# Attention's first and last pair: transposes in another order and other banks, another order of the load queue, and the first queries issued by ScalarE

**Profiler page.** One profiled execution on the slowest core, in us unless ns is written; L12 is line 12 of the kernel. 1 busy time (PEld: TensorE's weight loads), 2 busy tenths in 40 slices (PEclk: granted clock), 3 DMA queues, 4 the chain that ended last, 5 costly groups with the idle time before them and its releaser, 6 DMA issues.

```text
span 754.5 us, 12514 instructions
## 1 busy us (share of the span) xinstructions
PE 745.1 (99%) x4618; PEld 630.1 (84%) x4618; DVE 352.7 (47%) x706; ACT 232.5 (31%) x569; POOL 208.7 (28%) x170
## 2 busy tenths in 40 slices
PE   7999999999999999999999999999999999999998
PEld 5777777798988989898988898888888888888898
DVE  4776788755646465565676734212230330222030
ACT  5887888833232323323113011200200110020020
POOL 0344455663434344444360098000000000000000
PEclk9999999999999999999999999999999999999999
DMA  6576766430202001020227460001000100100010
GB/s 204 181 214 202 215 212 199 137 110 1 42 0 35 7 13 30 0 42 0 42 83 228 92 223 2 1 0 56 0 0 0 56 0 0 56 0 0 0 56 29
DMA packets 67573, 52.22 MB, mean 69 GB/s; under 512 B 41808, under 2 KB 54480, under 8 KB 67024
## 3 DMA queue, kind: packets, MB, share of 16 engines
q1 hardware_dynamic: 67536, 51.73, 23.5%
HBM read 42.21 MB, written 9.51 MB: 69 GB/s over the span
## 4 chain that ended last, share of the span: by engine, by line
PE 95%; DMA 1%; DVE 1%; SPq 1%; issue 1%; ACT 0%; DVEq 0%; ACTq 0%
PE PS L456 79%; PE PS L526 6%; PE PS L497 5%; PE PS L543 3%; PE PS L558 3%; DMA SPREAD<-inverse 1%; DVE UL L941 0%; PE PS L581 0%; SPq L323 0%; ACT PR L1015 0%; SPq L316 0%; DVE NMAX L718 0%; ACT PT L1025 0%; SPq L343 0%; SPq L322 0%
## 5 line engine op out<-in xcount | busy, mean ns | idle before, releaser
L1109 ACT ACTIVATE HH<-PS 128x512 fp32r<-128x512 f32 (+1 forms) x60 | 33.3, 555 | 250.0 <-PE PS L456 250.0
L456 PE MATMUL PS<-UH,C_HI 128*128 128x512 f32 (+1 forms) x240 | 88.5, 369 | 0.1
L456 PE MATMUL PS<-UH,C_LO 128*128 128x512 f32 (+1 forms) x240 | 88.4, 368 | 0.0
L456 PE MATMUL PS<-HH,C_LO 128*128 128x512 f32 (+1 forms) x240 | 88.4, 368 | 0.0
L456 PE MATMUL PS<-UL,C_HI 128*128 128x512 f32 (+1 forms) x240 | 88.4, 368 | 0.0
L456 PE MATMUL PS<-HH,C_HI 128*128 128x512 f32 (+1 forms) x240 | 88.4, 368 | 0.0
L1015 ACT ACTIVATE PR<-PS,NMAX 128x256 f32<-128x256 f32 (+3 forms) x144 | 74.9, 533 | 14.8 <-DVE NMAX L718 13.1
L980 DVE SCALAR_TENSOR_TENSOR HL_FRONT<-PS,HH 128x512 fp32r<-128x512 f32 (+1 forms) x50 | 31.9, 638 | 92.4 <-ACT HH L1109 92.4
L456 PE MATMUL PS<-HL_FRONT,C_HI 128*128 128x512 f32 (+1 forms) x200 | 73.7, 368 | 0.0
L1119 POOL TENSOR_TENSOR K2L<-RB,K2H 128x384 fp32r<-128x384 f32 x48 | 49.2, 1025 | 77.6 <-ACT K2H L1069 77.6
L718 DVE TENSOR_REDUCE NMAX<-PS 128x1 f32<-128x256 f32 (+3 forms) x144 | 61.8, 484 | 16.8 <-PE PS L497 16.2
(11 more groups left out here) (102 smaller groups left out, 1425.3 us busy)
## 6 DMA issues: line engine op xcount, KB each, us to landing
KR<-in_kT SPq DMA_DIRECT2D x15, 576.0 KB, 5.8
C_RAW<-in_w_c SPq DMA_DIRECT2D x4, 1536.0 KB, 10.2
QR<-in_qT SPq DMA_DIRECT2D x15, 320.0 KB, 3.8
SPREAD<-inverse SPq DMA_DIRECT2D x32, 144.0 KB, 3.4
VB<-in_v SPq DMA_DIRECT2D x16, 256.0 KB, 2.7
out<-XU SPq DMA_DIRECT2D x4, 1024.0 KB, 3.9
xt<-TURNED SPq DMA_DIRECT2D x60, 64.0 KB, 2.0
WKR_RAW<-in_w_kr SPq DMA_DIRECT2D x8, 384.0 KB, 4.7
```

The costliest lines, as they stand in the source:

```text
L456: last = nc.tensor.matmul(o, a, b, start=start and i == 0, stop=stop and i == n - 1)
L1109: nc.scalar.activation(HH[:, f, 0:width], PS[:, f % 3, 0:width], ACT.Relu).then_inc(h_hi, 1)
```

**Old kernel.**

| what | value |
|---|---|
| median of three executions | 753.93 us (753.37 to 755.84) |
| the profiled execution's own time, its span | 756.28 us, 754.5 us |
| PE, PEld busy | 745.1 us (99%), 630.1 us (84%) |
| DVE, ACT, POOL busy | 352.7 us (47%), 232.5 us (31%), 208.7 us (28%) |
| chain that ended last, by engine | PE 95%, DMA 1%, DVE 1% |
| KR loads | 15 of 576.0 KB, 5.8 us from issue to landing |
| IDF load (identity matrix) | 64.0 KB, 6.5 us from issue to landing |

**Computes.**

```python
def _attn_ref(q, k, v):                       # (4, 8, 576, 64)
    scores = scale * np.matmul(q, k.transpose(0, 1, 3, 2))
    mask = block_i >= block_j                 # blocks of 64
    scores = np.where(mask, scores, -1000000000.0)
    scores = scores - np.max(scores, axis=-1, keepdims=True)
    attn = np.exp(scores)
    attn = attn / (np.sum(attn, axis=-1, keepdims=True) + 1e-09)
    return np.matmul(attn, v)
...
x = attn_out.transpose(0, 2, 1, 3).reshape(B, S, H * D)
xk = mu_k * x + (1.0 - mu_k) * x_prev
xr = mu_r * x + (1.0 - mu_r) * x_prev
k = np.maximum(xk @ w_k, 0.0)
x = 1.0 / (1.0 + np.exp(-(xr @ w_r))) * (k * k @ w_v)
...
h = np.maximum(x.transpose(0, 2, 1) @ w_tok1, 0.0) @ w_tok2
u = x + h.transpose(0, 2, 1)
out = u + np.maximum(u @ w_ch1, 0.0) @ w_ch2
```

**Change tried.** The first pair transposes SMALL, THREES and FOURS as soon as their exponentials are there and has banks of its own; VectorE copies its SMALL group before the inverse sums. The last pair transposes SMALL, EIGHTS, SIXES, SEVENS in this order into banks that nothing else holds. Keys lie in memory as one order in full and the other cut by two blocks (512 KB for a pair), and the first pair's keys come in four loads. The first pair's three query loads are issued by ScalarE. The queue issues values and queries ahead of the inverses. GpSimd scales the second pair's queries. The wait for the expert layer's weights is divided into two, and its mixing factors come with the identity matrix.

```diff
+SHORT = S - 2 * BLOCK
...
-TURNED_BANK = (4, 3, 5, 5, 4, 3, 7)
+TURNED_BANK, LAST_BANK, FIRST_BANK = (4, 3, 5, 5, 4, 3, 7), (4, 3, 5, 0, 1, 2, 7), (4, 5, 3, 4, 5, 7, 7)
+LAST_TURNS = (SMALL, EIGHTS, SIXES, SEVENS)
+FIRST_TURNS = (SMALL, THREES, FOURS, INVERSE, EIGHTS, SEVENS, SIXES)
...
-        KR = at("KR", P3, [2, 2, S])
+        KR = at("KR", P3, [2, S + SHORT])
...
+        CONST = at("CONST", o + 1536, [P + 2 * CD])
+        IDF, MU = CONST[:, 0:P], CONST[:, P:P + 2 * CD].rearrange("p (z c) -> p z c", z=2)
...
         def turn_count(it, s, g):
+            if isinstance(it, int) and it * 2 + s == 0:
+                return FIRST_TURNS.index(g)
+            if isinstance(it, int) and it * 2 + s == PAIRS - 1 and g > INVERSE:
+                return it * 14 + 7 * s + 3 + LAST_TURNS.index(g)
             return it * 14 + 7 * s + g
...
+        def turned_bank_of(it, s, g):
+
+            pair = it * 2 + s if isinstance(it, int) else None
+            return {0: FIRST_BANK, PAIRS - 1: LAST_BANK}.get(pair, TURNED_BANK)[g]
...
-                    sp.wait_ge(first_q, 3 + s)
+                    sp.wait_ge(second_q if s else first_q, 1 if s else 3)
                 sp.dma_start(QR[:, s, :, :], qT[pair]).then_inc(q_in[s], 16)
...
-            sp.dma_start(KR[:, 0, :, 0:4 * BLOCK], kT[0][:, :, 0:4 * BLOCK]).then_inc(first_key, 16)
-            sp.dma_start(QR[:, 0, EARLY, :], qT[0][:, EARLY, :]).then_inc(first_query, 16)
-            sp.dma_start(KR[:, 0, :, 4 * BLOCK:6 * BLOCK], kT[0][:, :, 4 * BLOCK:6 * BLOCK]).then_inc(second_key, 16)
-            sp.dma_start(QR[:, 0, MIDDLE, :], qT[0][:, MIDDLE, :]).then_inc(second_query, 16)
-            sp.dma_start(KR[:, 0, :, 6 * BLOCK:S], kT[0][:, :, 6 * BLOCK:S]).then_inc(k_in[0], 16)
-            sp.dma_start(QR[:, 0, LATE, :], qT[0][:, LATE, :]).then_inc(q_in[0], 16)
+            sp.dma_start(KR[:, 0, 0:4 * BLOCK], kT[0][:, 0:4 * BLOCK]).then_inc(first_key, 16)
+            sp.dma_start(KR[:, 0, S:S + 6 * BLOCK], kT[0][:, S:S + 6 * BLOCK]).then_inc(second_key, 16)
+            sp.dma_start(KR[:, 0, 4 * BLOCK:S], kT[0][:, 4 * BLOCK:S]).then_inc(k_in[0], 16)
+            sp.dma_start(KR[:, 0, S + 6 * BLOCK:S + SHORT], kT[0][:, S + 6 * BLOCK:S + SHORT]).then_inc(last_key, 16)
             queries(0, 1)
             keys(0, 1)
-            sp.dma_start(IDF[:, :], const).then_inc(const_in, 16)
+            sp.dma_start(CONST[:, :], const).then_inc(const_in, 16)
             values(0, 0)
             queries(1, 0)
+            keys(1, 0)
             queries(1, 1)
-            keys(1, 0)
             for n in range(PAIRS):
-                inverses_out(*divmod(n, 2))
                 if n + 1 < PAIRS:
                     values(*divmod(n + 1, 2))
                 if n + 4 < PAIRS:
                     queries(*divmod(n + 4, 2))
+                inverses_out(*divmod(n, 2))
...
-                if n == 3:
-                    sp.dma_start(MU[:, 0, :], mu_k.rearrange("(c p) -> p c", p=P), allow_slow_non_contiguous=True).then_inc(mu_in, 16)
-                    sp.dma_start(MU[:, 1, :], mu_r.rearrange("(c p) -> p c", p=P), allow_slow_non_contiguous=True).then_inc(mu_in, 16)
...
                     if pair == 1:
-                        pe.wait_ge(first_q, 4)
+                        pe.wait_ge(second_q, 1)
...
                     pe.wait_ge(k_in[0], 16)
+                    pe.wait_ge(last_key, 16)
                     pe.wait_ge(first_q, 3)
...
-                    if pair:
+                    if pair == 1:
+                        pe.wait_ge(pt_act, kept_by_act(0, 0, INVERSE))
+                    elif pair:
                         pe.wait_ge(pt_dve, kept_by_dve(*prior, SMALL))
...
+                        keys = KR[rows, s, (0 if swapped else S) + lo:(0 if swapped else S) + hi]
                         last = nc.tensor.matmul(PS[DH * h:DH * h + DH, bank + c, at0:at0 + hi - lo], QS[rows, s, j + c, :],
-                                                KR[rows, s, swapped, lo:hi], start=True, stop=True)
+                                                keys, start=True, stop=True)
...
-                if g == THREES:
-                    pe.wait_ge(exp_done, raised(it, s, 5 if pair else 8) + E_FREE)
-                    if pair:
-                        pe.wait_ge(pt_act, kept_by_act(*prior, SIXES))
+                if pair == 0:
+                    pe.wait_ge(exp_done, {SMALL: 4, THREES: 6, FOURS: 6}.get(g, 9) + E_FREE)
+                    if g == INVERSE:
+                        pe.wait_ge(rinv_done, 1)
+                    elif g == SEVENS:
+                        pe.wait_ge(pt_act, kept_by_act(0, 0, THREES))
+                    elif g == SIXES:
+                        pe.wait_ge(pt_act, kept_by_act(0, 0, FOURS))
+                    elif g == EIGHTS:
+                        pe.wait_ge(pt_dve, kept_by_dve(0, 0, SMALL))
+                elif g == THREES:
+                    pe.wait_ge(exp_done, raised(it, s, 5) + E_FREE)
+                    pe.wait_ge(pt_act, kept_by_act(*prior, SEVENS if pair == 1 else SIXES))
                 elif g == FOURS:
                     pe.wait_ge(exp_done, raised(it, s, 8) + E_FREE)
                 elif g == INVERSE:
                     pe.wait_ge(rinv_done, pair + 1)
-                    if pair:
-                        pe.wait_ge(pt_act, kept_by_act(*prior, SEVENS))
-                elif g == SEVENS:
-                    pe.wait_ge(exp_done, raised(it, s, 7) + E_FREE)
-                    pe.wait_ge(pt_act, kept_by_act(it, s, INVERSE))
-                elif g == SIXES:
-                    pe.wait_ge(pt_act, kept_by_act(it, s, THREES))
-                elif g == SMALL:
-                    pe.wait_ge(pt_act, kept_by_act(it, s, FOURS))
+                    pe.wait_ge(pt_act, kept_by_act(*prior, SEVENS))
+                elif g in (SEVENS, SIXES, SMALL):
+                    pe.wait_ge(exp_done, raised(it, s, 8) + E_FREE)
+                    if pair < PAIRS - 1:
+                        pe.wait_ge(pt_act, kept_by_act(it, s, {SEVENS: INVERSE, SIXES: THREES, SMALL: FOURS}[g]))
                 else:
                     pe.wait_ge(x_back_done, pair + XB_FREE)
                 for n, (j, b) in enumerate(GROUPS[g]):
                     first = POFF[j] + P * b
-                    last = nc.tensor.matmul(PS[:, TURNED_BANK[g], P * n:P * n + P], PR[:, first:first + P],
+                    last = nc.tensor.matmul(PS[:, turned_bank_of(it, s, g), P * n:P * n + P], PR[:, first:first + P],
                                             IDF[:, :], is_transpose=True, start=True, stop=True)
                 last.then_inc(t_ready, 1)
...
             def step(it, s, more):
 
-                for g in (THREES, FOURS, INVERSE):
+                first = it * 2 + s == 0
+                for g in FIRST_TURNS[0:3] if first else (THREES, FOURS, INVERSE):
                     turn(it, s, g)
                 for j in SCORES[0:6] if more else ():
                     scores(*ahead(it, s, 1), j)
-                for g in (SEVENS, SIXES, SMALL, EIGHTS):
+                for g in FIRST_TURNS[3:7] if first else (SEVENS, SIXES, SMALL, EIGHTS) if more else LAST_TURNS:
                     turn(it, s, g)
                 for j in SCORES[6:9] if more else ():
                     scores(*ahead(it, s, 1), j)
...
-            pe.wait_ge(wb_hi, 2 * (PAIRS // 2))
-            pe.wait_ge(wb_lo, 2 * (PAIRS // 2))
+            pe.wait_ge(wb_hi, 2 * (PAIRS // 2) - 1)
+            pe.wait_ge(wb_lo, 2 * (PAIRS // 2) - 1)
             with pe.Fori(0, TILES) as t:
                 pe.wait_ge(x_hi, t * 8 + CD)
...
+                pe.wait_ge(wb_hi, 2 * (PAIRS // 2))
+                pe.wait_ge(wb_lo, 2 * (PAIRS // 2))
                 pe.wait_ge(gated, t * 3 + G_FREE)
...
             def step(it, s, before, more, chunk):
+
+                early = (SMALL,) if not before else ()
+                for g in early:
+                    keep_turned(it, s, g)
                 inverse_sums(it, s)
                 if before:
                     keep_front(*before)
@@ -802,7 +826,7 @@
...
-                for g in BY_DVE:
+                for g in BY_DVE[len(early):]:
                     keep_turned(it, s, g)
...
-                if j == 2:
+                if j == 4:
                     dve.wait_ge(q_in[0], 16)
                     nc.vector.tensor_scalar(QS[:, 0, LATE, :], QR[:, 0, LATE, :], DH ** -0.5, None, ALU.mult).then_inc(first_q, 1)
-                if j == 5:
-                    dve.wait_ge(q_in[1], 16)
-                    nc.vector.tensor_scalar(QS[:, 1, :, :], QR[:, 1, :, :], DH ** -0.5, None, ALU.mult).then_inc(first_q, 1)
...
-                act.wait_ge(t_ready, turn_count(it, s, GROUP_OF[j]) - 6 + T_FREE)
+                if isinstance(it, int) and it * 2 + s == 1:
+                    act.wait_ge(t_ready, FIRST_TURNS.index(GROUP_OF[j]) + 1 + T_FREE)
+                else:
+                    act.wait_ge(t_ready, it * 14 + 7 * s + GROUP_OF[j] - 6 + T_FREE)
...
```

(53 more changed lines are left out.)

**Forecast.** TensorE was taken to set the time nearly everywhere, with gains only at the first pair, first write-back and last pair: 1.2 + 1.1 + 0.3 + 0.6 + 1.2 = 4.4 us, so 753.9 becomes 749.5 us, range 746.8 to 752.3.

**Outcome.** Change in run time: -0.73%.

The changed kernel took 751.24 us (median of 11 executions, 750.01 to 753.24). Beside them the kernel before took 756.7 us (11 executions, 753.37 to 759.36). The ratio is 0.9927, with a 95% interval of 0.9909 to 0.9944, or about 5.5 us of 756.7. The profiled execution took 751.24 us with a span of 749.5 us, 5.0 us under the span before.

The account below looks back on a forecast made before the run.

Parts of the forecast that it names:

- The last pair: At the last pair's transposes: separate banks end the 0.9 us bank wait, the 0.70 us copy of SMALL is hidden; 1.2 us.
- The divided wait for the expert layer's weights: At the expert layer's weights: dividing the wait meets no wait of TensorE, so it gains 0.
- The order of the first pair's transposes: First pair: SMALL, THREES and FOURS transposes fill TensorE's idle gap, INVERSE still waits; 1.2 us net.
- The clock: Behind the first pair's gap: some 3.5 us near half speed cost about 1.7 us, of which 1.1 us is won.
- The loads at the start: At the start: earlier keys and queries add 0.3 us, because the warm-up runs until 4.9 us.
- The write-back: Around the first write-back: inverses leave after values and queries are issued, shortening the way back; 0.6 us of a 1.0 us XU wait.

**Why the prediction was right, and where its steps were not.**

**The outcome.** I forecast 749.5 us, 4.4 us less than the first three executions of the kernel before. The measured ratio of 0.9927 is about 5.5 us, and the changed kernel took 751.24 us, against 756.7 us for the kernel before measured beside it. The main cause is that TensorE no longer stands idle at the two ends of attention: the traces of both kernels put attention's end at 154.95 us before and 149.91 us after, and those 5.04 us are the whole difference of the spans (754.5 and 749.5 us). Of them 3.46 us were won by the time the last pair's transposes begin, and 1.58 us in the last pair itself. About 1.2 us of the 3.46 us are a fall of the clock that the traced execution of the kernel before had and many of its executions have not.

The mechanism at the two ends was the one forecast. That the sum came so near is partly luck: the last pair brought more than its term, the divided wait, priced at nothing, was needed to keep that, the gain counted at the write-back did not appear, and the terms of the clock and of the loads change from execution to execution.

**The last pair: right, slightly small.** I counted 1.2 us for separate banks and the early copy of the transposed group SMALL. With its old order and banks put back alone, the last pair took 7.33 us again instead of 5.75 us, so the step is worth 1.58 us in the trace. That is the 0.9 us wait for a bank and the 0.70 us copy together, which I had discounted. Banks and order were not put back one by one.

**The divided wait for the expert layer's weights: wrong.** I counted 0, because the kernel before shows no wait of TensorE there. That reads a wait list as if the schedule around it stood still. The last weight piece that GpSimd prepares, WV_LO, in the kernel before and in the changed one:

```profile
152.93 1.27 POOL L1119 TENSOR_TENSOR WV_LO<-WV_RAW,WV_HI 128x512 fp32r<-128x512 f32 x1
```

```profile
150.45 1.29 POOL L1145 TENSOR_TENSOR WV_LO<-WV_RAW,WV_HI 128x512 fp32r<-128x512 f32 x1
```

Before, it ended at 154.20 us, only 0.75 us ahead of the end of attention, so a larger gain than that was bound to meet it unless the piece itself moved. It did move, by 2.46 us to 151.74 us, but attention moved by 5.04 us to 149.91 us. With the wait put back in one piece, TensorE stood still for 1.8 us and the ratio rose from 0.9927 to 0.997. The division is no gain on top; without it the gain of the last pair would have been turned into a new wait. Little slack is left in the first half of the divided wait too. Its last piece, WKR_LO, ended at 149.06 us in the changed kernel, 0.85 us ahead of the end of attention, and in the trace with the first pair's old order and seven matmuls in its gap TensorE stood for 0.55 us at it.

**The order of the first pair's transposes: right in kind, larger at first and then mostly spent.** I counted 1.2 us, and thought that the transpose of the inverse sums (INVERSE) would still hold TensorE ahead of the second pair's scores. It does not: the change puts INVERSE behind the first six of these scores, and TensorE goes from twelve transposes straight to them. The lead over the kernel before grew from 0.8 to 2.6 us between the first maxima and the second pair's scores. But TensorE then came to the third pair's scores ahead of the first pair's write-back (the inverses go out to memory, come back, and VectorE multiplies the result by them into XU), and the lead shrank from 4.0 to 3.1 us around a stop of 0.61 us for XU. With the old order put back alone, and the clock at full speed in the traced execution, the second pair's scores began 1.29 us later and the last pair only 0.38 us later. In these traces, most of what the order won was lost again to that wait. By the ratios (0.9956 with the old order, 0.9927 without) order and clock together are worth about 2.2 us, near the 2.3 us that I counted for both; the intervals overlap, so that sum is not shown.

**The clock: right in kind, but not in every execution.** I counted 1.1 us as if the clock fell in every execution. In the profiled execution of the kernel before it fell to 0.50 behind a 1.93 us gap, the lower of the two levels of 2.4 and 1.2 GHz, and the second pair's first scores took 2.62 us instead of the 1.41 us after. But of 32 later executions of that kernel 20 had a mean granted clock under 1.0, and 12 did not (the mean does not say where it fell; in the traced execution it was behind the gap). With the old order of the first pair put back, four of seven had it; with seven matmuls more in the gap, none of seven; in the changed kernel, none of eleven; in the three other runs that have no gap of that length, none of eighteen. In the run with the old order the executions with a fall have a median of 753.02 us and those without 751.57 us, 1.45 us less. By an estimate from these numbers the filled gap is worth about 20/32 of that on the mean, 0.9 us. As a time this was not shown: filling the gap moved the median from 752.85 to 752.22 us, within the intervals. Nor is 1.45 us the price everywhere: with the weights' wait in one piece, four executions with a fall have a median of 755.24 us and the eight without 752.46 us, 2.8 us apart. The Trainium skill, page "TensorE: Matmul & The Clock Gate", section "What's actually happening", says that the gate follows how busy the array has been of late, and that its watch runs on freely, so that the point of change moves from run to run. These counts agree with that.

**The loads at the start: not shown.** I counted 0.3 us, and the changed kernel's trace has the first maxima 0.8 us earlier than the kernel before. But six traces of kernels with the new loads have them between 6.12 and 7.26 us, and the trace with the last pair's old order has them at 7.26 us, as in the kernel before. So a single pair of traces cannot price this step. With the three query loads given back to SyncE alone, the kernel took 750.4 us (ratio 0.9919), so issuing them from ScalarE won nothing that was measured. The shorter key loads and the quicker issues from SyncE (0.39 to 0.43 us each instead of 0.55 to 0.69 us) were not undone by themselves.

**The write-back: the way back is shorter, but the counted wait was not there.** I counted 0.6 us of a 1.0 us wait for XU won around the first write-back, because values and queries no longer stand between the store of the inverses and the loads of the spread rows. The two waits that make up this 1.0 us end at 34.45 and 70.32 us, and at the first write-back the kernel before has none. In the changed kernel both are gone, but TensorE now stops for 0.61 us at the first write-back, where it arrives sooner, and for 1.03 us at 102.02 us: 1.6 us in total. The new queue order itself does what I said: with the old one put back alone, the way from store to use took 8.16 us instead of 7.47 us, and the stop at the first write-back 1.31 us instead of 0.61 us. That run's median is 753.52 us, and its traced execution took 751.69 us with attention ending 0.45 us later than in the changed kernel; what made the other executions slower stays open.

**What cannot be said.** The ratios of the runs with the first pair's order (0.9956), the last pair (0.9954) or the queue's order (0.995) undone have intervals of about 0.0017 to either side, which touch or overlap the changed kernel's 0.9909 to 0.9944. Their shares above rest on the traces, one execution each, and the starts of these differ by up to 1.1 us. The shares do not add up, since the divided wait is worth something only because the rest is there. GpSimd's scaling of the second pair's queries, the shorter keys and the mixing factors' new load were not undone by themselves.

**What to carry to other kernels.**

A wait that the profile does not show now can be the next one: before pricing a relaxed wait at zero, read when its releaser ends and compare that with where the change will move the waiter. In these runs a gap of almost 2 us on TensorE cost its own length and, in some executions, 1.4 us or more of half clock behind it, so read the granted clock of several executions and not of one trace. When work is pulled forward, follow the lead along the following steps: here a round trip through memory, without a stop at this place before, took back most of what the new order had won in the traces. And before a lead of under 1 us between two traces is explained, compare it with the same step in the traces of other runs that do not touch it.

**What the runs showed of the hardware.**

In these traces a VectorE scaling from SBUF to SBUF was held until a GpSimd multiplication on SBUF had ended. The same scaling of 128x256 float32 took 0.28 us in the three traces where it ended before GpSimd's 1.25 us multiplication began, and 0.47, 0.65, 0.88 and 1.36 us in the four traces where it met that multiplication; in each of these it ended 0.15 us or so after GpSimd had finished. The Trainium skill, page "GPSIMD Engine Reference", section "Key points", says that GpSimd shares its SBUF interfaces with VectorE and that VectorE instructions in a two-port mode contend with it; these traces agree, and put the price at the whole rest of the GpSimd operation; which mode the scaling ran in, no trace shows. Moving the second pair's scaling to GpSimd thus took 0.49 us from VectorE and brought, in four of seven traces, 0.2 to 1.1 us of delay to the scaling that the first pair's last scores need.

Two loads of 144.0 KB took 4.1 us from issue to use where the last values and queries on the same queue had been issued 4.6 us earlier, and 5.8 us where 608 KB of values and queries had been issued within the 2 us ahead of them. That is one trace of each.
